# Another layout of one slot's hand-written order: MoE fills counted by their length, phase transposes later, score steps further apart

## The chip, the cores and the metric

The kernel runs on one core of one Trainium2 chip. The metric is device microseconds (us) of one execution. Of the kernel before, three runs gave 1795.08 us as median, 1794.04 the lowest and 1795.53 the highest.

## The reference, cut to what matters

A gated linear recurrence over 768 positions (4 batches, 8 heads, head size 48) feeds a gated MoE layer (384 to 1536 and back), and that a second one (384 to 768 and back) that takes the largest of three products. All is float32; there are 3072 tokens of 384 features.

```python
a_n = a * (np.minimum(mag, 0.999) / (mag + 1e-6))     # a = a_re + i a_im, mag = |a|
for t in range(S):
    state = a_n[t][:, None] * state                  # complex, D x D for each head
    state += k[t] (outer) v[t]                         # into the real part
    y[t] = q[t] @ real(state)
x  = silu(y @ w_gate) * (y @ w_val) @ w_out            # "MoE 1", y as 3072 x 384
x2 = maximum(maximum(x @ w1, x @ w2), x @ w3) @ w_out2 # "MoE 2"
```

## The kernel before, in words

**Slots and tiles.** The recurrence is cut into 16 slots: for each of 4 batches two units of 384 positions, and in each unit two quads of four heads. Two slots, one after the other, complete a unit, which is a tile of 384 tokens for the MoE layers. The first two slots stand alone (`early_slot`, not touched by the change). In the 14 others the recurrence of a new slot is interleaved with the MoE work of the tile that was completed before: an even slot ("slot A") opens with the transposes of the finished tile (`first`, three groups on TensorE at L543, copied to `xT` by ScalarE at L681) and carries the MoE fills 0 to 24, an odd slot ("slot B") carries fills 25 to 47. After the last slot the last tile's fills run alone. Twelve of the 14 slots stand in a loop over batches that has four slots in its body (A, B, A, B).

**Fills.** A fill is one group of matmuls into one of four PSUM banks (`moe_fill`, L404 to L434). Fills 0 to 23 are gate and value blocks (L411, three products of 384 columns), 24 to 26 the output of MoE 1 (L418, twelve products each), 27 to 44 the three branches of MoE 2 (L425, three products each), 45 to 47 its output (L432, six products each). In float32 each product stands as two matmuls in the trace, so a fill of three products is a row of x6. ScalarE empties a bank by Silu or copy, VectorE by multiply or maximum.

**The attention steps of a slot.** On TensorE: `T0` to `T8` transpose the rotated keys, the decays and the rotated queries (L467); each is copied out by ScalarE (L659) from one of two PSUM banks, so `T(i)` waits for the copy of `T(i-2)`. `S0` to `S15` are the score steps (L493, twelve matmuls of 64 columns, or shorter forms at the end): eight levels, two head pairs, level c and pair hd in step 2c+hd. From level 1 on, a step waits for VectorE's update of the keys and queries of the same level and pair (`update`, L768 to L785); VectorE's own step S(i) makes the update for level c, pair hd and then drains the scores of the step before. `K0` to `K2` transpose the keys again, `U` makes the state's increments, `Y0` and `Y1` the output.

**The phases of the next slot.** Beside this, the decays of the next slot are prepared. ScalarE squares them (`a0`, L623), VectorE adds (`d0`, `d1`), ScalarE makes a reciprocal root by Ln, Exp and Square (`a1`, L630 to L634, each of the first two with a table load), VectorE refines it (`d2`, L826 and L828; `d3`, L830 and L833, where the first instruction raises `rho_ready`). That releases GpSimd (`slot`, L1004): it normalises (L293, L294), runs a chain of eleven complex products (L299 to L304) and raises `local_ready`. TensorE's step `bp` waits for that (L438) and transposes the last column (L442); ScalarE copies it (L645), GpSimd scans it (L327 to L330) and raises `bp_ready`. TensorE's step `pre` waits for that (L447) and transposes it back (L451); ScalarE copies it (L650); VectorE multiplies it in (`c0`, L856; `c1`, L860; `c2`, L862 and L863) and raises `u_ready`. GpSimd then rotates keys and queries (L339), which `T0` and `T6` of the next slot wait for, and which free the buffers for the loads of the slot after.

**What sets the order.** Every engine runs its instructions in the order of the program, and that order is written by `plan` (L85). It has a list of places for the attention steps, in units of one fill, adds the fills of the slot at their own places, and sorts. TensorE and ScalarE take the sorted list as it is; VectorE takes it with the fills placed 1.15 later (`LAG`; 0.3 for fills 43 and 44). GpSimd's order (L992) and the load queue's are written apart and aren't touched. In the kernel before, fill number i of a slot stands at place i + 0.5, whatever its length.

Of the kernel before, what the change touches and what calls it, by code (L numbers as in the profile page):

```python
# [27 lines left out]
B, H, S, D = 4, 8, 768, 48  # L28
# [18 lines left out]
KM, K1, K2 = DM // P, DF1 // P, DF2 // P  # L47
TOK = 384
TILES = UNITS
LEVELS = 8  # L50
# [7 lines left out]
F_O1 = 2 * K1  # L58
F_W = F_O1 + KM
F_O2 = F_W + 3 * K2  # L60
# [21 lines left out]
EARLY_AHEAD = ("a0", "d0", "d1", "a1", "d2", "d3", "a2")  # L82


def plan(moe, lag=0.0):  # L85

    att = [(1.1 + 0.25 * i, ("T", i)) for i in range(9)]
    att += [(3.6 + 0.9 * i, ("S", i)) for i in range(2 * LEVELS)]
    att += [(18.55, "end"), (19.6, ("K", 0)), (19.7, ("K", 1)), (19.8, ("K", 2)), (20.7, "U"), (22.7, ("Y", 0)),
            (23.7, ("Y", 1))]
    att += [(3.2, "a1"), (5.2, "d2"), (6.2, "d3"), (6.21, "a2"), (7.2, "d4"), (8.2, "d5"), (9.2, "d6"),
            (11.4, "bp"), (17.2, "pre"), (17.3, "c0"), (18.27, "c1"), (19.24, "c2"),
            (21.5, "a0"), (22.9, "d0"), (22.91, "d1")]
    steps = [(at, ("att", a)) for at, a in att]
    for i, f in enumerate(moe):

        steps.append((i + 0.5 + (min(lag, 0.3) if F_O2 - 2 <= f < F_O2 else lag), ("moe", f)))
    return [x for _, x in sorted(steps, key=lambda x: x[0])]


# [20 lines left out]
def program(nc, q, k, v, a_re, a_im, wg, wv, wo, w1, w2, w3, wo2, out):  # L125
    ctx = ExitStack()
    with ctx:
# [275 lines left out]
        def _(pe):  # L403
# [145 lines left out]
            def slot(b, p, moe):  # L549
                if p % QUADS == 0:  # L550
                    first(b, p)
                for kind, a in plan(moe):
                    if kind == "moe":
                        moe_fill(b, p // QUADS - 1, a)
                    elif has(b, p, a):
                        step(b, p + (a in AHEAD), a)
# [19 lines left out]
        def _(act):  # L576
# [107 lines left out]
            def slot(b, p, moe):  # L684
                if p % QUADS == 0:
                    first(b, p)
                for kind, a in plan(moe):
                    if kind == "moe":
                        moe_fill(b, p // QUADS - 1, a)
                    elif has(b, p, a):  # L690
                        step(b, p + (a in AHEAD), a)
# [24 lines left out]
        def _(dve):  # L716
# [214 lines left out]
            def slot(b, p, moe):  # L931
                for kind, a in plan(moe, LAG):
                    if kind == "moe":
                        moe_fill(b, p // QUADS - 1, a)
                    elif has(b, p, a):
                        step(b, p + (a in AHEAD), a)
# [125 lines left out]
```

How the kernel before makes its waits and increments, by code:

```python
        def wait(eng, s, value):  # L227
            if not isinstance(value, int) or value > 0:
                eng.wait_ge(s, value)
# [31 lines left out]
        def last_y(eng, b, p):  # L262
            if isinstance(b, int) and b == 0 and p == 0:
                return
            for f in (TR_Y, TR_Y + 1):
                eng.wait_ge(tr_filled[f % 2], tr_value(b, p - 1, f))
# [38 lines left out]
        def phase_start(eng, link, gate, b, p):  # L306
            if not is_early(b, p):
                eng.wait_ge(u_ready, per_slot(b, p, 1, 1 - QUADS))
                eng.sem_inc(gate, 1)
            W = bp[:, quad_of(p)]
            link(eng.tensor_copy(W[:, :, 0:HQ], W[:, :, P:P + HQ] if unit_of(p) else bp_one[:]))
# [53 lines left out]
            def load_v(b, p):  # L366
                src = v.rearrange("b h (u n s) d -> u s (b h) n d", u=UNITS, s=CH)[unit_of(p)]
                rows = [src[:, bass.ds(b * H + (p // SLOTS * H + quad_of(p) * HQ + h), 1)].rearrange(
                    "s o n d -> s (o n) d") for h in range(HQ)]
                if p > 0:
                    for f in (TR_Y, TR_Y + 1):
                        sp.wait_ge(tr_filled[f % 2], tr_value(b, p - 1, f))
                        sp.sem_inc(sp_gate, 1)
                for h in range(HQ):
                    dst = vc[:, h // HG, h % HG * NU:(h % HG + 1) * NU, :]
                    sp.dma_start(dst, rows[h]).then_inc(ld_v, 16)
# [27 lines left out]
            def moe_fill(b, t, f):  # L404
                bank = f % 4
                pe.wait_ge(mo_drained[bank], mo_value(b, t, f))
                if f < F_O1:
```

## Time and profile before

| | |
|---|---|
| median of three runs | 1795.08 us |
| the profiled execution | 1792.56 us |
| its span, first to last instruction | 1790.7 us |
| mean granted TensorE clock | 0.919 |
| TensorE busy with matmuls | 1601.8 us |
| VectorE busy | 864.6 us |
| GpSimd busy | 615.4 us |
| ScalarE busy | 409.7 us |
| DMA, mean over the span | 23 GB/s |

Rows of a timeline give start, duration, engine, line, operation, output and inputs, shape and count; in square brackets stand the idle time just before on that engine and what ended it. "POOLq L1010" is GpSimd's signal at L1010 (`local_ready`). The rows of waits give total, number and the longest. PEclk is the granted TensorE clock: 1.00 is 2.4 GHz, 0.50 is 1.2 GHz, and a value between is a stretch that holds both. A matmul's end is modelled and overlaps the next start, so lengths are best read from start to start.

### The profile page before, as it was taken

What the parts mean: (1) busy time and instruction counts of PE and PEld (TensorE: products, weight loads), DVE (VectorE), ACT (ScalarE), POOL (GpSimd) and SP (SyncE); (2) the same over time, 40 slices, a digit from 0 to 9 for tenths busy, and PEclk for the clock granted to TensorE, in tenths of its full rate; (3) what the DMA queues carried; (4) which work ended last, traced back from release to release, by engine and by line L of the source; (5) the groups of instructions that cost most, each with busy time, mean ns of one, the idle gap of its engine ahead of it and who ended that gap; (6) DMA issues with size and microseconds to landing.
All of it is one profiled execution on the core that took longest, in us unless ns stands there. A gap on an engine that the chain in (4) does not pass through costs nothing.

```text
span 1790.7 us, 23552 instructions
## 1 busy us (share of the span) xinstructions
PE 1601.8 (89%) x8328; PEld 1124.7 (63%) x8328; DVE 864.6 (48%) x1532; ACT 409.7 (23%) x670; POOL 615.4 (34%) x981
## 2 busy tenths in 40 slices
PE   0688889999898989999899898989989898999999
PEld 0578666656566666666666566666666666666655
DVE  6778463654616464273645536265451736434001
ACT  2330411314122141212313050131413123110100
POOL 1413081452617254071723607154360816300000
PEclk9755689998999998998999988999899999999999
DMA  8000101010010100001010010101001010000000
GB/s 310 27 21 1 33 1 34 1 34 14 1 34 1 49 1 27 8 1 47 1 34 1 1 48 1 34 1 40 8 1 33 1 47 0 8 0 6 9 0 14
DMA packets 42735, 41.75 MB, mean 23 GB/s; under 512 B 27120, under 2 KB 32496, under 8 KB 42608
## 3 DMA queue, kind: packets, MB, share of 16 engines
q1 hardware_dynamic: 39152, 35.40, 6.4%
q10 hardware_dynamic: 3456, 4.72, 0.7%
q8 instruction: 72, 1.18, 0.3%
q14 instruction: 55, 0.45, 0.1%
HBM read 35.39 MB, written 4.72 MB: 22 GB/s over the span
## 4 chain that ended last, share of the span: by engine, by line
PE 37%; issue 28%; POOL 20%; DVE 9%; ACT 2%; DMA 2%; POOLq 1%; SPq 0%; DVEq 0%; ACTq 0%
PE mo L425 10%; PE mo L411 10%; PE sc L493 8%; POOL chain_tmp L299 6%; POOL un L304 4%; POOL un L303 4%; PE mo L418 3%; DMA un<-in_a_im_dram 2%; PE mo L432 2%; POOL q L339 2%; POOL un L293 1%; POOL un L294 1%; DVE QT L785 1%; POOL tmp L339 1%; DVE AT L807 1%
## 5 line engine op out<-in xcount | busy, mean ns | idle before, releaser
L493 PEld LDWEIGHTS sc<-QT,KT 96*128 96x128 f32 (+1 forms) x2688 | 339.1, 203 | 99.8 <-DVE KT L779 34.5
L493 PE MATMUL sc<-QT,KT 96*128 96x64 f32 (+1 forms) x2688 | 346.2, 286 | 24.9 <-DVE KT L779 17.7
L425 PE MATMUL mo<-x2T,w_sb 128*128 128x384 f32 x864 | 314.2, 507 | 0.7 <-ACT x2T L589 0.7
L293 POOL TENSOR_TENSOR un<-un,tmp 128x576 f32<-128x576 f32 x14 | 27.7, 1978 | 653.6 <-DVE tmp L830 653.6
L411 PE MATMUL mo<-xT,wg_sb 128*128 128x384 f32 x576 | 225.4, 531 | 5.1 <-ACT xT L681 3.9
L411 PE MATMUL mo<-xT,wv_sb 128*128 128x384 f32 x576 | 219.5, 520 | 0.0
L425 PEld LDWEIGHTS mo<-x2T,w_sb 128*128 128x128 f32 x864 | 160.3, 196 | 91.6 <-issue 8.6
L807 DVE COPY_PREDICATED AT<-masks,sc 128x384 f32<-128x384 uint32 x192 | 123.0, 641 | 145.8 <-PE sc L493 145.6
L418 PE MATMUL mo<-h,wo_sb 128*128 128x384 f32 x576 | 188.7, 487 | 0.0
L411 PEld LDWEIGHTS mo<-xT,wg_sb 128*128 128x128 f32 x576 | 112.2, 205 | 73.8 <-issue 19.4
L418 PEld LDWEIGHTS mo<-h,wo_sb 128*128 128x128 f32 x576 | 108.4, 190 | 72.6
L411 PEld LDWEIGHTS mo<-xT,wv_sb 128*128 128x128 f32 x576 | 110.2, 203 | 62.0 <-issue 9.1
L748 DVE TENSOR_TENSOR h<-h,mo 128x384 f32<-128x384 f32 x96 | 52.6, 548 | 197.3 <-PE mo L411 193.5
L584 ACT ACTIVATE h<-mo 128x384 f32<-128x384 f32 x96 | 46.9, 489 | 354.1 <-PE mo L411 354.1
L785 DVE TENSOR_TENSOR QT<-QT,MB 96x384 f32<-96x384 f32 x192 | 126.8, 660 | 0.0
L784 DVE TENSOR_TENSOR KT<-KT,MB 96x384 f32<-96x384 f32 x192 | 121.1, 631 | 9.7 <-DVE h L748 1.4
L900 DVE TENSOR_TENSOR MB<-MT 96x768 f32<-96x768 f32 x16 | 15.5, 970 | 221.8 <-ACT MT L659 221.8
L299 POOL TENSOR_TENSOR chain_tmp<-un 128x192 f32<-128x192 f32 x154 | 111.4, 724 | 12.1
L432 PE MATMUL mo<-wo_sb,h 128*128 128x384 f32 x288 | 96.5, 490 | 6.7 <-DVE h L760 6.7
L339 POOL TENSOR_TENSOR tmp<-kn,un 128x576 f32<-128x576 f32 x26 | 36.0, 1404 | 172.6 <-DVE un L863 172.6
L760 DVE TENSOR_TENSOR h<-h,mo 128x384 f32<-128x384 f32 x96 | 52.6, 548 | 79.1 <-PE mo L425 78.9
L304 POOL TENSOR_TENSOR un<-chain_tmp 128x48 f32<-128x48 f32 x154 | 87.4, 568 | 0.0
(126 smaller groups left out, 1852.6 us busy)
## 6 DMA issues: line engine op xcount, KB each, us to landing
kn<-in_k_dram SPq DMA_DIRECT2D x16, 288.0 KB, 4.2
qn<-in_q_dram SPq DMA_DIRECT2D x16, 288.0 KB, 4.2
vc<-in_v_dram SPq DMA_DIRECT2D x64, 72.0 KB, 2.2
out_dram<-o_sb ACTq DMA_DIRECT2D x24, 192.0 KB, 1.9
un<-in_a_re_dram SPq DMA_DIRECT2D x15, 288.0 KB, 3.2
un<-in_a_im_dram SPq DMA_DIRECT2D x15, 288.0 KB, 3.2
w_sb<-in_moe_w_dram SPq DMA_DIRECT2D x3, 1152.0 KB, 15.3
wg_sb<-in_moe_w_gate_dram SPq DMA_DIRECT2D x1, 2304.0 KB, 10.6
```

What stands on the lines that cost most here:

```text
L299: link(eng.tensor_tensor(t[:].rearrange("x (c e) d -> x c e d", c=2), un[:, :, j - 1:j, :].to_broadcast([P, 2, 2, D]), un[:, :, j, :].rear ...
L303: eng.tensor_tensor(un[:, 0, j, :], t[:, 0], t[:, 3], ALU.subtract)
L304: link(eng.tensor_tensor(un[:, 1, j, :], t[:, 1], t[:, 2], ALU.add))
L339: ins = eng.tensor_tensor(dst[:, :, c, :], src[:], un[:, c], ALU.mult)
L411: last = nc.tensor.matmul(mo[bank][:, 0:TOK], w[:, c, g * P:(g + 1) * P], xT[:, c, :], start=c == 0, stop=c == KM - 1)
L418: last = nc.tensor.matmul(mo[bank][:, 0:TOK], wo_sb[:, g, m * P:(m + 1) * P], h1[:, g, :], start=g == 0, stop=g == K1 - 1)
L425: last = nc.tensor.matmul(mo[bank][:, 0:TOK], w3_sb[i][:, c, g * P:(g + 1) * P], x2T[:, c, :], start=c == 0, stop=c == KM - 1)
L432: last = nc.tensor.matmul(mo[bank][:, 0:DM], h2[:, g, n * P:(n + 1) * P], wo2_sb[:, g, :], start=g == 0, stop=g == K2 - 1)
L493: last = nc.tensor.matmul(sc[0:m, hd, n * HALF:(n + 1) * HALF], KT[:, lo:lo + m], rhs, start=True, stop=True)
L784: nc.vector.tensor_tensor(Kl, Kl, right, ALU.mult)
L785: nc.vector.tensor_tensor(Qr, Qr, left, ALU.mult).then_inc(leveled, 1)
L807: nc.vector.copy_predicated(dst, mask, src).then_inc(sc_drained[hd], 1)
```

## The change

`plan` alone is changed. A fill now stands at the middle of its length, counted in fills of three products: fills 24 to 26 have length 4, fills 45 to 47 length 2, all others 1. A slot A is then 28 long and a slot B 32, where they were 25 and 23. The transposes `T0` to `T8` stand from 0.3 in steps of 0.35 (before from 1.1 in steps of 0.25), the score steps from 3.9 in steps of 1.05 (before from 3.6 in steps of 0.9), `bp` at 13.0 (11.4), `pre` at 18.6 (17.2), `c0` to `c2` at 18.7, 19.6, 20.5 (17.3, 18.27, 19.24), `d3` and `a2` at 5.9 and 5.91 (6.2 and 6.21), and the steps of the slot's end later by 1.4 to 3.

```diff
+def length(f):
+    return K1 / KM if F_O1 <= f < F_W else K2 / KM if f >= F_O2 else 1.0
...
-    att = [(1.1 + 0.25 * i, ("T", i)) for i in range(9)]
-    att += [(3.6 + 0.9 * i, ("S", i)) for i in range(2 * LEVELS)]
-    att += [(18.55, "end"), (19.6, ("K", 0)), (19.7, ("K", 1)), (19.8, ("K", 2)), (20.7, "U"), (22.7, ("Y", 0)),
-            (23.7, ("Y", 1))]
-    att += [(3.2, "a1"), (5.2, "d2"), (6.2, "d3"), (6.21, "a2"), (7.2, "d4"), (8.2, "d5"), (9.2, "d6"),
-            (11.4, "bp"), (17.2, "pre"), (17.3, "c0"), (18.27, "c1"), (19.24, "c2"),
-            (21.5, "a0"), (22.9, "d0"), (22.91, "d1")]
+    att = [(0.3 + 0.35 * i, ("T", i)) for i in range(9)]
+    att += [(3.9 + 1.05 * i, ("S", i)) for i in range(2 * LEVELS)]
+    att += [(20.9, "end"), (21.9, ("K", 0)), (22.0, ("K", 1)), (22.1, ("K", 2)), (23.1, "U"), (25.1, ("Y", 0)),
+            (26.1, ("Y", 1))]
+    att += [(3.2, "a1"), (5.2, "d2"), (5.9, "d3"), (5.91, "a2"), (7.2, "d4"), (8.2, "d5"), (9.2, "d6"),
+            (13.0, "bp"), (18.6, "pre"), (18.7, "c0"), (19.6, "c1"), (20.5, "c2"),
+            (24.5, "a0"), (25.5, "d0"), (25.51, "d1")]
     steps = [(at, ("att", a)) for at, a in att]
-    for i, f in enumerate(moe):
-        steps.append((i + 0.5 + (min(lag, 0.3) if F_O2 - 2 <= f < F_O2 else lag), ("moe", f)))
+    start = 0.0
+    for f in moe:
+        late = min(lag, 0.3) if F_O2 - 2 <= f < F_O2 else lag
+        steps.append((start + length(f) / 2 + late, ("moe", f)))
+        start += length(f)
     return [x for _, x in sorted(steps, key=lambda x: x[0])]
```

The orders that follow (m is a fill), as far as the prediction speaks of them:

```
TensorE, A before: m0 T0 T1 m1 T2 T3 T4 T5 m2 T6 T7 T8 m3 S0 S1 m4 S2 m5 S3 ... S7 m10 S8 bp m11 S9 ... S14 m16 S15 pre m17 m18 m19 K U
TensorE, A after:  T0 m0 T1 T2 T3 m1 T4 T5 T6 m2 T7 T8 m3 S0 m4 S1 m5 S2 m6 S3 ... m11 S8 m12 bp S9 ... S12 m16 m17 S13 m18 S14 pre m19 S15 m20 m21 K
TensorE, B before: m25 T0 T1 m26 T2 T3 T4 T5 m27 T6 T7 T8 m28 S0 S1 m29 S2 m30 S3 ... S8 bp m36 S9 ... K m45 U m46 m47 Y0 Y1
TensorE, B after:  T0 T1 T2 T3 T4 m25 T5 T6 T7 T8 S0 S1 S2 m26 S3 S4 m27 S5 m28 S6 ... S8 m31 bp S9 ... S13 m37 S14 pre m38 S15 m39 m40 K m41 U m42 m43 Y0 m44 Y1 m45 m46 m47
VectorE, B before: S0 S1 m28 d2 S2 m29 d3 S3 S4 d4 ... S15 c0 m41 c1 end m43 c2 m44 U d0 d1
VectorE, B after:  S0 S1 d2 d3 S2 S3 d4 S4 d5 S5 d6 S6 ... S14 c0 c1 S15 m37 c2 m38 end m40 U m41 m43 d0 d1 m44
```

On VectorE in slot A the same two places read `m3 S1 d2 d3 S2` (before `S1 m3 d2 S2 d3`) and `S14 m17 c0 c1 S15 c2` (before `S15 c0 c1 end`).

## Rows read from the trace of the kernel before

**Rows 1.** The page's first part: busy time of each engine

```profile
PE 1601.8 (89%) x8328; PEld 1124.7 (63%) x8328; DVE 864.6 (48%) x1532; ACT 409.7 (23%) x670; POOL 615.4 (34%) x981
```

**Rows 2.** Who waited for whom, whole span: total us, times, longest us

```profile
PE tr L442 <- POOLq L1010: 58.4, 13, 5.0
...
PE mo L432 <- DVE h L760: 6.7, 7, 1.0
```

**Rows 3.** Timeline of TensorE, the opening of one slot A

```profile
620.96 1.54 PE L543 MATMUL tr<-ident,y_sb 128*128 128x128 f32 x6 [1.54 <-issue]
...
624.41 4.20 PE L411 MATMUL mo<-xT,wg_sb 128*128 128x384 f32 x6 [0.65 <-ACT xT L681]
...
632.18 0.60 PE L467 MATMUL tr<-ident,tmp 128*96 128x128 f32 x4
```

**Rows 4.** Timeline of TensorE, the middle of the same slot A

```profile
640.27 2.79 PE L493 MATMUL sc<-QT,KT 96*128 96x64 f32 x24
642.90 2.15 PE L411 MATMUL mo<-xT,wg_sb 128*128 128x384 f32 x6
645.75 1.55 PE L493 MATMUL sc<-QT,KT 96*128 96x64 f32 x12 [0.69 <-DVE KT L779]
...
672.39 0.59 PE L442 MATMUL tr<-ident,un 128*48 128x128 f32 x2 [4.74 <-POOLq L1010]
...
682.30 2.79 PE L493 MATMUL sc<-QT,KT 96*128 96x64 f32 x24
...
696.10 0.32 PE L451 MATMUL tr<-ident,bp 48*128 48x48 f32 x2
```

**Rows 5.** Timeline of TensorE, the middle of the slot B before it

```profile
535.58 2.10 PE L425 MATMUL mo<-x2T,w_sb 128*128 128x384 f32 x6
...
542.99 1.55 PE L493 MATMUL sc<-QT,KT 96*128 96x64 f32 x12 [0.70 <-DVE KT L779]
...
547.30 1.55 PE L493 MATMUL sc<-QT,KT 96*128 96x64 f32 x12 [0.76 <-DVE KT L779]
...
570.10 0.59 PE L442 MATMUL tr<-ident,un 128*48 128x128 f32 x2 [4.15 <-POOLq L1010]
...
576.29 2.15 PE L425 MATMUL mo<-x2T,w_sb 128*128 128x384 f32 x6
```

**Rows 6.** Timeline of TensorE after the same wait in an earlier slot B

```profile
360.61 0.52 PE L442 MATMUL tr<-ident,un 128*48 128x128 f32 x2 [4.15 <-POOLq L1010]
...
364.45 1.45 PE L493 MATMUL sc<-QT,KT 96*128 96x64 f32 x12
```

**Rows 7.** Stretches of 2 us: length, busy by engine, then PEclk, DMA share, GB/s

```profile
620.00:622.00 2.00, 1.04 (x5) 1.04 (x6) 0.00 (x0) 0.00 (x0) 0.00 (x0) 0.53 0.45 88
670.00:672.00 2.00, 0.00 (x0) 0.00 (x0) 0.00 (x0) 0.00 (x0) 1.76 (x6) 0.83 0.00 0
680.00:682.00 2.00, 2.00 (x6) 1.04 (x5) 1.85 (x3) 0.00 (x0) 1.92 (x4) 0.61 0.00 0
```

**Rows 8.** Timeline of VectorE: the phase steps among the score steps

```profile
541.10 0.76 DVE L826 SCALAR_TENSOR_TENSOR tmp<-tmp 128x576 f32<-128x576 f32 x1 [0.92 <-ACT tmp L634]
...
545.60 1.64 DVE L779 TENSOR_TENSOR KT<-KT,MT 96x384 f32<-96x384 f32 x1
...
696.80 1.43 DVE L856 TENSOR_TENSOR tmp<-un,pre_sb 128x576 f32<-128x576 f32 x2 [2.10 <-ACT pre_sb L650]
...
699.72 0.56 DVE L784 TENSOR_TENSOR KT<-KT,MB 96x384 f32<-96x384 f32 x1
```

**Rows 9.** Timeline of GpSimd: start of the chain, end of the scan

```profile
646.91 1.98 POOL L293 TENSOR_TENSOR un<-un,tmp 128x576 f32<-128x576 f32 x1 [40.69 <-DVE tmp L830]
...
688.96 0.19 POOL L330 TENSOR_TENSOR bp<-bp_tmp 48x4 f32<-48x4 f32 x1
```

**Rows 10.** Groups by line on ScalarE: busy us, mean ns | idle before

```profile
L630 ACT ACT_TABLE_LOAD x16 | 20.5, 1283 | 4.3 <-DVE un L863 3.3 <-DVE h L863 0.7
L632 ACT ACT_TABLE_LOAD x16 | 20.5, 1283 | 0.3
```

## The prediction

> **What bounds the kernel now.** The page's busy times first: TensorE works 1601.8 us of the span, no other engine half of it [rows 1]. So a change of order pays where TensorE stands idle or runs at its lower clock. The list of waits names the largest idle: thirteen times TensorE sits at `bp` until GpSimd has ended its chain, 58.4 us in all [rows 2]. The timeline of a slot A shows one, 4.74 us [rows 4], that of a slot B 4.15 us [rows 5]; the other score steps wait 0.7 or 0.76 us at S2 and S3. The clock shows the second loss: in the wait of slot A it falls to half towards 671.3 (0.83 in the stretch 670 to 672) [rows 7], some 3.7 us after TensorE went idle, and is back at 681.2 (0.61 in 680 to 682). At the opening of slot A it falls as early as 620.1 (0.53), though TensorE was idle for 1.5 us only [rows 3]; before that it had done `Y0` and `Y1`, small matmuls. TensorE in steady state has little other idle time. So I follow, for TensorE, what each moved step now stands behind.
>
> **Part by part.** Fills cost 1.95 to 2.0 us at the full clock, S0 and S1 together 2.63 (640.27 to 642.90) [rows 4], a transposing step 0.45 (0.60 with its modelled end) [rows 3].
>
> *The wait at `bp`, slot A.* T8 ends one fill before S0, at 638.3. GpSimd starts 8.6 later and `bp` runs 25.5 after that [rows 4, 9]. `d3` now stands ahead of S2's update and drain on VectorE, two instructions of about half a microsecond (one such takes 0.56) [rows 8], so GpSimd starts about 1.0 us sooner, and `bp` could run 33.1 after T8. TensorE came to it 29.35 after T8 (672.39 less 4.74) [rows 4]. It now has two more fills ahead of it (m11, m12: 3.9) and waits 0.9 more at S2 (below): 34.1. No wait is left, by 1 us. *Slot B:* there fill m26 with its length of four stands inside, and TensorE arrives far later than GpSimd. Gain 58.4.
>
> *The clock behind it.* From 672.39 to 682.30 lie `bp`, two fills and a score step, 5.6 us at the full clock: 4.3 lost [rows 4]. In slot B 570.10 to 576.29 against 3.65: 2.5 lost [rows 5]; an earlier slot B 3.84 against 2.3: 1.5 [rows 6]. I take 2.7 for the thirteen, 35; bounds 20 and 56.
>
> *The opening of slot A* (six of these, and the last tile's). Fills 45 to 47, 12 us of dense matmuls, now stand between `Y1` and the transposes. From Y1's end at 619.4 to the end of m1 at 632.18 are 12.8 us [rows 3]; the transposes with their copies (3.0 at the full clock), T0, T1 and two fills make 7.8. So 4.9 gained there if the clock holds. The row shown has a longer wait than others must have; I take 4.0, so 28. Bounds: 5 in all, if the clock falls still; 34.
>
> *The end of slot B.* m45 no longer follows the fill whose maximum it needs: 6.7 gained [rows 2].
>
> *A new wait at S2, slot B.* Now T5 to T8, S0, S1, S2 follow each other with no fill between. S2 needs VectorE's update, which stands behind `d2` and `d3`; `d2` waits for ScalarE's `a1`, and that is queued behind the copy of T8. `d2` starts 5.5 after T8 (535.58 to 541.10) [rows 5, 8]; `d2` and `d3` are four instructions of at most 0.76, 2.9 with gaps; the update takes 1.64 right behind `d3`, beside GpSimd's L293 (the row of 545.60). S2 can start 10.1 after T8, and TensorE has S0 and S1 for that time: 7.5 idle, in place of 0.70 and 0.76 [rows 5]. Queued behind it is m26. Six slots (the last has no next phase) at 6.0: 36 lost. An idle time longer than at `bp` drops the clock each time; m26 then starts slow: 3.0 each, between 1.5 and 4.3 as above, 18 lost.
>
> *S2 in slot A.* Ahead of it lie three fills, S0 and S1, 8.5 of the same 10.1: 1.6 in place of 0.69 [rows 4]. Seven: 6 lost.
>
> *A new wait at S15.* `pre` moves ahead of S15 on TensorE, `c0` and `c1` ahead of S15's update on VectorE. `c0` starts 0.70 after `pre` (696.10 to 696.80) [rows 4, 8], the next update 3.62 after it (699.72), and takes 1.0: S15 can start 4.7 after `pre`, where TensorE has `pre` and one fill, 2.2. It waits 2.5, with two fills queued behind, in thirteen slots: 32.5 lost. Does the clock fall? It did after 1.5 idle behind small matmuls and after 4.2; here 2.5 stand between fills. I let it fall in about half, 14 lost; bounds 0 (it holds) and 56 (4.3 each). `pre` itself waits for nothing new: the scan ends 16.8 after `bp` [rows 9], TensorE now needs about 18.
>
> *Small.* T0 to T4 stand together in slot B and wait for each other's copies: 0.4 in each slot, 5 lost. Behind m26, VectorE has `d5` and `d6` closer together: 2.5 lost. `Y0` in slot A has one fill behind `U` instead of two; the update it waits for is about as long: 1 lost, a fill each if that cover is gone. The later `c2` delays GpSimd's rotations, the loads behind them on the load queue, and `a0`, `d0`: all hidden, since a fill of length four (A) or three of two (B) now end the slot; gone, it would cost T0 a wait as long as the delay, some 3 us. The output DMAs that ScalarE issues for fills 45 to 47 now stand before the copies of the opening; that is inside the 3.0.
>
> *Sum:* -58.4 - 35 - 28 - 6.7 + 36 + 18 + 6 + 32.5 + 14 + 5 + 2.5 + 1 = -13 us. Against the profiled execution's 1792.56 that is 1779.5; it stood 2.5 below the median of the runs, so 1782, and I say 1783.
>
> *A rule against the rows.* In both new waits at S2, `a1` is the longest piece, and the rows show a table load of 1283 ns at both Ln and Exp, 16 of each [rows 10]. The Trainium skill (ScalarE: Activation LUTs, section "Table sets: the hidden batching unit") says Ln followed by Exp needs one load, as one set holds both. By that `a1` would be 1.3 shorter and the sum some 16 us lower, 1767; the trace doesn't bear it out, so it gets no chance of its own.
>
> **The rivals.**
> *The clock holds at S15.* Each such idle time is shorter than the one that `bp` had before the clock fell, and has a fill before it. Against it: the fall after 1.5 us at the opening. Then the 14 go: -27, 1768.
> *The clock falls at every S15, dearly* (the slower side). Place: fills m20 and m21 behind S15; price: up to the 4.3 of the longest row in place of a mean of 1.1. All thirteen at 4.0 make 52 for 14: +25, 1820. It decides from a mean of 2.3 on. For it: the opening's fall; against it: dense fills on both sides.
> *The change doesn't do what it says: `bp` still waits in slot A.* The margin is 1 us out of 34. If TensorE loses less at S2 or GpSimd's chain gets slower, 1 us of wait and something of the clock stay in seven slots, about 13 us: no change, 1795. In slot B nothing speaks for it.
>
> **How the numbers follow.** Forecast 0.52, its own range 1772 to 1790; clock holds 0.17; slower 0.18; wait stays 0.13. Most of the sum is a balance of large terms (128 gained, 115 lost), so the range is wide: 1760 to 1808 takes in the first rival, the third and the nearer half of the slower one. Runs of this kernel tell 0.2% (3.6 us) from no change. Faster: the forecast but for its edge, and the first rival, 0.67; slower 0.19; same 0.14.
>
> **What would show it.** In the changed profile: no wait for L1010 at L442; in slot B one wait of about 6.6 us of TensorE at the third score step, ended by VectorE's L779, with half clock on m26; in 13 slots some 2.5 us before the last score step, ended by L785; fill 0 of slot A at 2 us instead of 4.2. Wrong would be: waits at L442 in slot A of more than 1 us, half clock at the opening as before, or S2 in slot B without its wait.

## The result and the profile after

The changed kernel takes **1847.2 us** (median of four runs, 1844.4 to 1853.2), the kernel before 1794.84 beside it: a ratio of 1.0296 (95% interval 1.0274 to 1.0318). The prediction had said 1783 with a range of 1760 to 1808; the slowest of its rivals stood at 1820. The profiled execution took 1846.26 us with a span of 1844.4, 53.7 more than before; the granted clock has a mean of 0.912.

The lines of the code stand 8 lower in the changed kernel (L501 was L493). The page's first part, against [rows 1]: TensorE's busy time is 7 us more, VectorE's 54 more, and no engine has more instructions.

```profile
PE 1608.5 (87%) x8328; PEld 1127.1 (61%) x8328; DVE 918.9 (50%) x1532; ACT 412.6 (22%) x670; POOL 610.5 (33%) x981
```

The list of waits, whole span, answers to [rows 2] (L450 was L442, L511 the `K` step of L503).

```profile
PE sc L501 <- DVE KT L787: 55.6, 15, 6.4
PE sc L501 <- DVE QT L793: 36.6, 27, 2.3
PE tr L511 <- DVE QT L793: 35.1, 15, 3.9
...
PE tr L551 <- ACT xT L689: 12.9, 7, 3.8
```

The wait for GpSimd's L1010 at `bp` is gone altogether. Four other waits have come: score steps that wait for VectorE's update at S2 (L787) and at S15 (L793), the transposes `K` that wait for the last update, and the opening of slot A, whose third transpose waits for ScalarE's copy. The first two had been forecast. The third, 35 us, had not.

Where the 53.7 us came from can be added up from TensorE's own rows, from the first opening of a slot A to the end: the idle time between its matmuls, and the matmul time that lies in stretches granted at half clock (half of it counts as lost: a fill at half clock takes 4.20 us in [rows 3], another 2.15 in [rows 4]). Idle time went from 107.6 to 151.8 us (+44.2), half-clock time from 139.3 to 162.6 (+11.7 lost), the number of such stretches from 21 to 37. Together that is +56, 2 more than the span shows. In the table each "wait" is net of what the same step waited before, and each "clock" is half of the half-clock time at and behind the step.

| term | predicted | measured |
|---|---|---|
| wait at `bp` | -58.4 | -58.4 |
| clock behind it | -35 | -37 |
| opening of slot A | -28 | -15 |
| m45 at the end of slot B | -6.7 | -6 |
| S2 and S3, slot B: wait, clock | +36, +18 | +28, +26 |
| S2, slot A: wait, clock | +6, 0 | +7, +12 |
| S15: wait, clock | +32.5, +14 | +28.5, +20.5 |
| `K0`: wait, clock | not in the sum | +33.4, +11.9 |
| the rest: T steps, S0, d5 and d6, Y0 | +8.5 | +5 |
| sum | -13 | +56 |

TensorE in the same slot A as [rows 4]: S2 and its fill, `bp`, `pre`, S15 and its fill, `K0`.

```profile
666.09 1.64 PE L501 MATMUL sc<-QT,KT 96*128 96x64 f32 x12 [1.72 <-DVE KT L787]
667.52 3.79 PE L419 MATMUL mo<-xT,wg_sb 128*128 128x384 f32 x6
...
690.82 0.38 PE L450 MATMUL tr<-ident,un 128*48 128x128 f32 x2
...
709.00 0.32 PE L459 MATMUL tr<-ident,bp 48*128 48x48 f32 x2
...
713.70 0.91 PE L501 MATMUL sc<-QT,KT 96*64 96x64 f32 x12 [2.25 <-DVE QT L793]
714.54 3.60 PE L419 MATMUL mo<-xT,wg_sb 128*128 128x384 f32 x6
...
722.58 0.87 PE L511 MATMUL tr<-ident,KT 96*128 96x96 f32 x8 [2.21 <-DVE QT L793]
```

`bp` waits for nothing. The fills behind S2 and S15 take 3.8 and 3.6 us where a fill takes 2: behind either wait the clock has fallen. The stretches of 2 us show it (columns as in [rows 7]), first behind S2, then behind S15.

```profile
668.00:670.00 2.00, 2.00 (x4) 1.01 (x3) 1.93 (x4) 0.66 (x1) 1.84 (x4) 0.50 0.00 0
714.00:716.00 2.00, 2.00 (x14) 1.30 (x13) 1.91 (x4) 0.00 (x0) 0.38 (x1) 0.80 0.00 0
716.00:718.00 2.00, 2.00 (x5) 1.07 (x4) 1.93 (x2) 0.00 (x0) 2.00 (x2) 0.50 0.00 0
```

TensorE in a slot B, which answers to [rows 5]: S0 with S1, S2, the long fill m26, S15, `K0`.

```profile
757.18 3.23 PE L501 MATMUL sc<-QT,KT 96*128 96x64 f32 x24 [0.67 <-ACT QT L667]
...
766.44 2.82 PE L501 MATMUL sc<-QT,KT 96*128 96x64 f32 x12 [6.02 <-DVE KT L787]
769.06 10.03 PE L426 MATMUL mo<-h,wo_sb 128*128 128x384 f32 x24
...
820.69 1.30 PE L501 MATMUL sc<-QT,KT 96*64 96x64 f32 x12 [2.18 <-DVE QT L793]
...
830.05 0.88 PE L511 MATMUL tr<-ident,KT 96*128 96x96 f32 x8 [2.77 <-DVE QT L793]
```

S2 waits 6.0 us, and S2 and m26 run slow behind it; S1 too is at half clock from 759.6 on (0.89 in the stretch 758 to 760), ahead of the wait. Why does `K0` wait? VectorE and GpSimd in the same slot B, from `c0` to the last update:

```profile
816.69 1.43 DVE L864 TENSOR_TENSOR tmp<-un,pre_sb 128x576 f32<-128x576 f32 x2 [2.80 <-ACT pre_sb L658]
...
819.61 0.56 DVE L792 TENSOR_TENSOR KT<-KT,MB 96x384 f32<-96x384 f32 x1
...
821.49 0.74 DVE L870 TENSOR_TENSOR un<-un,tmp 128x576 f32<-128x576 f32 x1
822.15 0.74 DVE L871 TENSOR_TENSOR un<-un,tmp 128x576 f32<-128x576 f32 x1
...
823.51 1.38 DVE L792 TENSOR_TENSOR KT<-KT,MB 96x384 f32<-96x384 f32 x1
824.81 1.76 DVE L793 TENSOR_TENSOR QT<-QT,MB 96x384 f32<-96x384 f32 x1
826.50 1.75 DVE L792 TENSOR_TENSOR KT<-KT,MB 96x384 f32<-96x384 f32 x1
828.17 1.75 DVE L793 TENSOR_TENSOR QT<-QT,MB 96x384 f32<-96x384 f32 x1
```

```profile
823.07 3.09 POOL L347 TENSOR_TENSOR tmp<-kn,un 128x576 f32<-128x576 f32 x2 [7.61 <-DVE un L871]
826.12 3.38 POOL L347 TENSOR_TENSOR q<-qn,un 128x576 f32<-128x576 f32 x2
```

L871 is the end of `c2`, which releases GpSimd's rotations. In the changed order `c2` stands ahead of `end`, the four last updates, so the four rotations run beside the four updates. An update that takes 0.56 alone (819.61) takes 1.38 to 1.76 beside them: 6.4 us for the four in place of 2.2. They end at 829.9, and `K0`, which needs them, starts at 830.05. So it is in all 13 slots: 52 updates of 1.37 to 1.76 us. Before the change `end` stood ahead of `c2`, and no update ran beside a rotation. `c2` itself (821.49, 822.15) also stands ahead of `end` now and takes 1.3 us there. Worked out from these rows, the stretch of 4.2 us is the larger part: without it `K0` would not wait its 2.8 us, while without `c2`'s own 1.3 us some 1.5 of the wait would stay.

### The profile page after: what moved, and what is told of

It reads as the page before. It is cut to its first block, busy times and chain, and to the rows that moved or that the text cites. A ratio compares the mean times of both kernels' runs of the same rounds, so it can differ in the third digit from the quotient of the medians.

```text
span 1844.4 us, 23550 instructions
## 1 busy us (share of the span) xinstructions
PE 1608.5 (87%) x8328; PEld 1127.1 (61%) x8328; DVE 918.9 (50%) x1532; ACT 412.6 (22%) x670; POOL 610.5 (33%) x981
## 4 chain that ended last, share of the span: by engine, by line
PE 71%; DVE 16%; ACT 6%; issue 5%; POOL 0%; ACTq 0%; DMA 0%; DVEq 0%; SPq 0%; POOLq 0%
PE mo L419 17%; PE mo L433 13%; PE sc L501 13%; PE mo L426 11%; PE mo L440 5%; DVE QT L793 3%; PE tr L475 3%; PE tr L537 2%; PE sc L522 2%; PE tr L539 2%; DVE KT L792 1%; DVE KT L787 1%; PE tr L511 1%; DVE un L868 1%; ACT L638 1%
## 5 line engine op out<-in xcount | busy, mean ns | idle before, releaser
L501 PEld LDWEIGHTS sc<-QT,KT 96*128 96x128 f32 (+1 forms) x2688 | 343.2, 204 | 159.9 <-DVE KT L787 61.1
L501 PE MATMUL sc<-QT,KT 96*128 96x64 f32 (+1 forms) x2688 | 348.6, 286 | 98.3 <-DVE KT L787 55.6
L433 PE MATMUL mo<-x2T,w_sb 128*128 128x384 f32 x864 | 321.2, 518 | 0.7 <-ACT x2T L597 0.7
L419 PE MATMUL mo<-xT,wg_sb 128*128 128x384 f32 x576 | 232.9, 546 | 0.6 <-issue 0.6
L419 PE MATMUL mo<-xT,wv_sb 128*128 128x384 f32 x576 | 207.7, 497 | 0.0
L426 PE MATMUL mo<-h,wo_sb 128*128 128x384 f32 x576 | 205.4, 517 | 0.0
L426 PEld LDWEIGHTS mo<-h,wo_sb 128*128 128x128 f32 x576 | 115.8, 204 | 78.3 <-issue 13.6
L793 DVE TENSOR_TENSOR QT<-QT,MB 96x384 f32<-96x384 f32 x192 | 160.7, 837 | 0.0
L792 DVE TENSOR_TENSOR KT<-KT,MB 96x384 f32<-96x384 f32 x192 | 141.1, 735 | 10.2 <-DVE h L768 1.8
L307 POOL TENSOR_TENSOR chain_tmp<-un 128x192 f32<-128x192 f32 x154 | 99.8, 648 | 12.1
L606 ACT COPY h<-mo 128x384 f32<-128x384 f32 x48 | 23.0, 479 | 335.9 <-PE mo L433 335.9
L806 DVE TENSOR_TENSOR AT<-sc,masks 128x384 f32<-128x384 f32 x64 | 35.5, 555 | 100.4 <-PE sc L501 100.3
```

The source lines that it names most:

```text
L307: link(eng.tensor_tensor(t[:].rearrange("x (c e) d -> x c e d", c=2), un[:, :, j - 1:j, :].to_broadcast([P, 2, 2, D]), un[:, :, j, :].rear ...
L419: last = nc.tensor.matmul(mo[bank][:, 0:TOK], w[:, c, g * P:(g + 1) * P], xT[:, c, :], start=c == 0, stop=c == KM - 1)
L426: last = nc.tensor.matmul(mo[bank][:, 0:TOK], wo_sb[:, g, m * P:(m + 1) * P], h1[:, g, :], start=g == 0, stop=g == K1 - 1)
L433: last = nc.tensor.matmul(mo[bank][:, 0:TOK], w3_sb[i][:, c, g * P:(g + 1) * P], x2T[:, c, :], start=c == 0, stop=c == KM - 1)
L501: last = nc.tensor.matmul(sc[0:m, hd, n * HALF:(n + 1) * HALF], KT[:, lo:lo + m], rhs, start=True, stop=True)
L792: nc.vector.tensor_tensor(Kl, Kl, right, ALU.mult)
```

## The experiments

Each was timed beside the kernel before, and the ratio is to that. All work out the whole reference.

**1. `c2` behind `end`.** The changed kernel with one step moved:

```diff
-            (13.0, "bp"), (18.6, "pre"), (18.7, "c0"), (19.6, "c1"), (20.5, "c2"),
+            (13.0, "bp"), (18.6, "pre"), (18.7, "c0"), (19.6, "c1"), (20.95, "c2"),
```

> Edit of the changed kernel: VectorE's step c2 stands at 20.95, behind the last score updates (end), not at 20.5 ahead of them. Theory: c2 releases GpSimd's rotations, these run beside the four last updates and stretch them (0.55 us to 1.75 us each in the changed kernel's trace), and K0 waits for them, 33 us in 13 slots, with 7 falls of the clock behind it (12 us). With c2 behind them the updates take 0.55 again, the wait at K0 is gone: 1847 - 45 = about 1802 us. Rival: K0 is late because S15 is late (2.2 us at c0 and c1): then the wait at K0 stays at 1.5 us or more and the time at 1837 or above.

Measured 1789.0 us (1783 to 1792), ratio 0.9971 (0.9960 to 0.9982): 58 us less than the changed kernel, 13 more than expected. The groups by line, where the mean of one stands behind the comma:

```profile
L793 DVE TENSOR_TENSOR QT<-QT,MB 96x384 f32<-96x384 f32 x192 | 129.5, 675 | 0.0
L792 DVE TENSOR_TENSOR KT<-KT,MB 96x384 f32<-96x384 f32 x192 | 116.5, 607 | 10.2 <-DVE h L768 1.8 <-DVE h L756 0.6
...
L511 PE MATMUL tr<-ident,KT 96*128 96x96 f32 x192 | 24.0, 266 | 5.0 <-ACT KN L671 3.3 <-DVE QT L793 1.7
```

The wait of `K0` on the update falls from 35.1 to 1.7 us, and the same two groups of updates stood in the changed kernel at

```profile
L793 DVE TENSOR_TENSOR QT<-QT,MB 96x384 f32<-96x384 f32 x192 | 160.7, 837 | 0.0
L792 DVE TENSOR_TENSOR KT<-KT,MB 96x384 f32<-96x384 f32 x192 | 141.1, 735 | 10.2 <-DVE h L768 1.8 <-DVE h L756 0.6
```

So 56 us of VectorE's time were the rotations beside them. The wait at S15 is the same as in the changed kernel (28.5 us in thirteen), so the rival, in which `K0` is late because S15 is, is refuted. Half-clock stretches go from 37 to 27 and give back 21 us, not the 12 behind `K0` alone: behind the same wait of 1.7 us at S2 of slot A the clock now falls in four of seven slots, where it fell in seven. One step of the order, moved by 0.45 of a fill, is worth the whole loss of the change.

**2. S2 behind fill 26.** The changed kernel, S2 alone:

```diff
-    att += [(3.9 + 1.05 * i, ("S", i)) for i in range(2 * LEVELS)]
+    att += [(3.9 + 1.05 * i + 0.05 * (i == 2), ("S", i)) for i in range(2 * LEVELS)]
```

> Edit of the changed kernel: S2 at 6.05 instead of 6.0, so that in slot B fill 26 (7.7 us) stands ahead of S2; slot A keeps its order. Theory: the six waits of 6 us at S2 in slot B and the half clock behind them (26 us) are what fill 26 would have covered; S3 and S4 now follow S2 at once and wait about 1.5 us for VectorE. 1847 - 50 = about 1797. Rival: VectorE's work between a1 and S5 is what limits there, so the wait only moves on to S4 and S5, 4 us or more each, and the clock falls there: 1822 or above.

Measured 1812.6 (1811 to 1822), ratio 1.0125 (1.0096 to 1.0154): 35 us of the 50 expected. TensorE in slot B:

```profile
749.38 9.22 PE L426 MATMUL mo<-h,wo_sb 128*128 128x384 f32 x24
758.44 2.79 PE L501 MATMUL sc<-QT,KT 96*128 96x64 f32 x24
...
762.49 2.82 PE L501 MATMUL sc<-QT,KT 96*128 96x64 f32 x12 [1.25 <-DVE QT L793]
```

The wait of 6 us is gone; one of 1.25 stands at S4, so the rival's waits of 4 us did not come. Idle time falls by 29 us, but the clock gives back only 5. m26 still needs 9.2 us for its 24 matmuls, against 8 at the full clock: in six of seven slots B the clock falls in S1, behind the transposes and S0, where no wait is longer than 0.67 us, and in all seven it falls at S4. So the long wait was not the clock's only cause there.

**3. The whole phase behind `end`.** The changed kernel, with `pre` and `c0` to `c2` moved past S15:

```diff
-            (13.0, "bp"), (18.6, "pre"), (18.7, "c0"), (19.6, "c1"), (20.5, "c2"),
+            (13.0, "bp"), (19.7, "pre"), (20.91, "c0"), (20.92, "c1"), (20.95, "c2"),
```

> Edit of the changed kernel: pre at 19.7 (behind S15 on TensorE), c0, c1 and c2 at 20.91, 20.92 and 20.95 (behind the last updates on VectorE). Theory: the wait at S15 (28.6 us, 20.5 of clock) comes from c0 and c1 ahead of its update, that at K0 (33.4 and 12) from c2 ahead of the last ones; both go: 1847 - 94 = about 1753. Rival: the later c2 delays the rotations and the loads behind them, a0 comes late, and Y or m45 waits for it, 3 us a slot: 1790.

Measured 1772.6 (1769 to 1778.5), ratio 0.9877 (0.9861 to 0.9893): midway between the forecast and the rival. The waits at S15 and `K0` are gone, and a new one came at `Y0` of slot A, seven times, since VectorE's states (L934) now stand behind the phase's products:

```profile
909.91 0.65 PE L537 MATMUL tr<-vc,AT 128*128 128x48 f32 x4 [1.41 <-DVEq L934]
```

It costs 9.8 us and, as the clock falls behind four of them, 12 more. That the later `c2` would make `Y` or m45 wait was the rival's idea; m45 waits 2 us in all, and `Y0` waits for VectorE's own order.

**4. `bp` alone.** The kernel before, with `bp` one fill later:

```diff
-            (11.4, "bp"), (17.2, "pre"), (17.3, "c0"), (18.27, "c1"), (19.24, "c2"),
+            (12.45, "bp"), (17.2, "pre"), (17.3, "c0"), (18.27, "c1"), (19.24, "c2"),
```

> Edit of the kernel before: bp at 12.45 instead of 11.4, so one fill and S9 more stand ahead of it, nothing else. Theory: that cover of 3.3 us is what the wait lacked: 13 waits of 4.5 us become 1.2 (58 to 16 us), the clock holds behind most (37 us to 10 or less), pre waits 0.7 more (9 us): 1795 - 60 = about 1735. Rival: the wait moves to pre, since the scan takes 16.8 us from bp on, and the clock falls there: 1770 or above.

Measured 1731.5 (1728.7 to 1732.8), ratio 0.9649 (0.9633 to 0.9665). What remains of the wait at `bp`, and a new one at `pre`:

```profile
PE tr L451 <- POOL bp L330: 16.1, 12, 1.5
PE tr L442 <- POOLq L1010: 15.9, 13, 1.8
```

The gain of 62 us is more than the 27 us of idle time saved, since half-clock time fell from 139 to 72 us. The largest reason for the change thus needed one number.

**5 and 6. The two halves of the change.** The fills by length with the steps at their old places, and the steps at their new places with fill i at i + 0.5.

```diff
-        steps.append((i + 0.5 + (min(lag, 0.3) if F_O2 - 2 <= f < F_O2 else lag), ("moe", f)))
+        steps.append((start + length(f) / 2 + late, ("moe", f)))
+        start += length(f)
```

> One part of the change alone: fills placed by their length, all attention steps at their old places. Slot A's order is then that of the kernel before; slot B has S0, S1, S2 and S3, S4, S5 with no fill between, and fills 43 to 47 behind Y1. Theory (the length alone makes the bunching in slot B): bp waits 4.7 us in slot A as before and not in slot B (-25 and -13 of clock), S2 waits 4.8 us there with half clock behind it and S4 and S5 1.5 each (+45), the opening gains about 15: about 1797 us, and no wait at S15 or K0, since pre, c0 to c2 and end keep their old order. Rival (the waits at S15 and K0 come with longer slots, not with the places): 1840.

Measured 1806.6 (1804 to 1811.5), ratio 1.0071 (1.0051 to 1.0090). `bp` in slot A waits as before (33.6 us in seven), in slot B no longer; what came in its place in slot B:

```profile
530.78 2.83 PE L501 MATMUL sc<-QT,KT 96*128 96x64 f32 x12 [3.69 <-DVE KT L787]
...
548.14 2.13 PE L501 MATMUL sc<-QT,KT 96*128 96x64 f32 x12 [1.53 <-DVE QT L793]
```

These are S2 and S5. Nothing waits for an update at S15 or `K0`, so the rival, in which longer slots bring those waits, is refuted. The time is 10 us above what was expected: the clock falls at S2 and once more at S5, 22 and 26 us lost in six slots.

```diff
+    att = [(0.3 + 0.35 * i, ("T", i)) for i in range(9)]
+    att += [(3.9 + 1.05 * i, ("S", i)) for i in range(2 * LEVELS)]
...
+            (13.0, "bp"), (18.6, "pre"), (18.7, "c0"), (19.6, "c1"), (20.5, "c2"),
```

> The other part alone: attention steps at their new places, fills by number as before. Theory: bp's wait goes (-58 and -37 of clock), S2 waits 1.7 in both kinds of slot with a fall behind it (+30), S15 waits 2.2 with a fall (+50), K0 waits in slot A, where two short fills cover it (+23), and not in slot B, where two fills of length two do; Y0 in slot B follows U at once and waits 3 us (+20): about 1815 us, slower than before. Rival (the length does all the harm): 1740.

Measured 1841.4 (1836 to 1845), ratio 1.0266 (1.0248 to 1.0283): a clear miss by 26 us. The waits:

```profile
PE sc L493 <- DVE QT L785: 36.0, 26, 2.6
PE sc L493 <- DVE KT L779: 31.8, 15, 3.1
...
PE tr L529 <- DVEq L926: 17.6, 9, 2.1
PE tr L503 <- DVE QT L785: 17.1, 9, 2.2
```

S15 and `K0` wait here too. What had not been seen is the end of slot B: with its places beyond the last fill, `U`, `Y0` and `Y1` stand together, `Y0` waits about 2 us, and the small matmuls of both `Y` run at half clock each time: 54 us lost behind seven falls. So the new places carry most of the harm of the change. The length alone makes the kernel slower too, by 11 us (waits and falls of the clock at S2 and S5 in slot B), and yet it saves the places from this last loss: the two parts don't simply add up.

**7. `bp`, `pre` and the phase, from the kernel before.**

```diff
-    att += [(18.55, "end"), (19.6, ("K", 0)), (19.7, ("K", 1)), (19.8, ("K", 2)), (20.7, "U"), (22.7, ("Y", 0)),
+    att += [(18.4, "end"), (19.6, ("K", 0)), (19.7, ("K", 1)), (19.8, ("K", 2)), (20.7, "U"), (22.7, ("Y", 0)),
...
-            (11.4, "bp"), (17.2, "pre"), (17.3, "c0"), (18.27, "c1"), (19.24, "c2"),
+            (12.55, "bp"), (17.55, "pre"), (18.42, "c0"), (18.44, "c1"), (19.24, "c2"),
```

> Edit of the kernel before: bp at 12.55 (two fills and S9 later), pre at 17.55 (one fill later), end at 18.4 ahead of c0 and c1 at 18.42 and 18.44, c2 stays. Theory: the 16 us that bp and the 16 us that pre still wait with bp at 12.45 go, and no update stands behind c0 to c2, so none waits at K0: 1731 - 30 = about 1702. Rival: pre later makes u_ready, the rotations and the loads late, and the opening or Y waits for them: 1725.

Measured 1732.9 (1732 to 1738), ratio 0.9664 (0.9648 to 0.9681): a miss, no better than run 4. `bp` has no wait, but `pre` has:

```profile
PE tr L451 <- POOL bp L330: 30.0, 13, 2.6
```

GpSimd's scan needs its 16.8 us after `bp` [rows 4, 9]; `pre` had been moved by less than `bp`.

**8. The same, with `Y0` and `Y1` together.**

```diff
-    att += [(18.4, "end"), (19.6, ("K", 0)), (19.7, ("K", 1)), (19.8, ("K", 2)), (20.7, "U"), (22.7, ("Y", 0)),
-            (23.7, ("Y", 1))]
+    att += [(18.4, "end"), (19.6, ("K", 0)), (19.7, ("K", 1)), (19.8, ("K", 2)), (20.7, "U"), (22.45, ("Y", 0)),
+            (22.48, ("Y", 1))]
```

> As the kernel with bp at 12.55 and pre at 17.55, and Y0 and Y1 at 22.45 and 22.48, so that fill 47 stands between Y1 and the opening of slot A, and in slot A three fills behind Y1. Theory: TensorE comes to the opening's transposes from dense matmuls and keeps its clock (26 us of clock in the kernel before), Y0 waits up to 1 us for VectorE: about 1680. Rival: the opening still waits for ScalarE's copies behind fill 47's and the clock falls all the same: 1700.

Measured 1757.3 (1756 to 1759), ratio 0.9792 (0.9776 to 0.9808): a miss in sign, 24 us more than run 7. The fills were to stand ahead of the opening, to keep the clock up for it. TensorE at the end of a slot B, behind `Y1` (at L529 to L531), and at the opening:

```profile
602.10 6.72 PE L432 MATMUL mo<-wo_sb,h 128*128 128x384 f32 x12
...
613.10 0.55 PE L543 MATMUL tr<-ident,y_sb 128*128 128x128 f32 x3 [3.62 <-ACT xT L681]
```

Six products, twelve matmuls in the trace, take 6.72 us, about 4 at the full clock. TensorE was not idle in `Y0` and `Y1` of slot B, and the clock fell in `Y1` all the same. In slot A, where `Y0` waits 0.5 to 1.1 us in most cases, it fell there too: 13 of the 14 slots in all, 3.4 us lost each. And the opening, now reached sooner, waits for ScalarE as in the changed kernel.

**9. The kernel before, mended by what was learnt.**

```diff
-    att += [(18.55, "end"), (19.6, ("K", 0)), (19.7, ("K", 1)), (19.8, ("K", 2)), (20.7, "U"), (22.7, ("Y", 0)),
-            (23.7, ("Y", 1))]
+    att += [(18.4, "end"), (19.6, ("K", 0)), (19.7, ("K", 1)), (19.8, ("K", 2)), (20.45, "U"), (21.45, ("Y", 0)),
+            (22.45, ("Y", 1))]
...
+            (12.55, "bp"), (18.55, "pre"), (18.6, "c0"), (18.62, "c1"), (19.24, "c2"),
```

> The kernel before with bp at 12.55, pre at 18.55 (behind two more fills, so that GpSimd's scan of 16.8 us fits between), end at 18.4, c0 and c1 at 18.6 and 18.62 behind it, U at 20.45, and Y0 and Y1 at 21.45 and 22.45, each with a fill behind it. Theory: the 30 us at pre of the kernel with bp at 12.55 go; Y0 and Y1 no longer stand together, so the clock holds at the opening (26 us), U and Y0 wait about 1 us each in slot A (+15): 1733 - 40 = about 1690. Rival: waits at U and Y0 on VectorE are longer and bring the clock down there: 1725.

Measured 1707.4 (1704 to 1711), ratio **0.9509** (0.9487 to 0.9531), the fastest of all, though 17 us above what was expected. The clock's mean is 0.950, no fall is left at `Y0` or `Y1`, and two of the waits left are

```profile
PE tr L543 <- ACT xT L681: 12.9, 7, 3.7
...
PE tr L451 <- POOL bp L330: 4.7, 7, 0.7
```

**10. The changed kernel, mended likewise.**

```diff
+    att += [(3.9 + 1.05 * i + 0.05 * (i == 2), ("S", i)) for i in range(2 * LEVELS)]
...
+    att += [(3.2, "a1"), (5.2, "d2"), (6.3, "d3"), (5.95, "a2"), (7.2, "d4"), (8.2, "d5"), (9.2, "d6"),
+            (13.4, "bp"), (19.7, "pre"), (20.91, "c0"), (20.92, "c1"), (20.95, "c2"),
```

> The changed kernel with every wait that was named taken out at once: S2 at 6.05 (fill 26 covers it in slot B), d3 at 6.3 behind S2 on VectorE and a2 at 5.95 (S2 in slot A), pre at 19.7 and c0 to c2 at 20.91 to 20.95 behind S15 and the last updates, bp at 13.4 one score step later. Theory (the list of causes is complete): of the 1772 us with the phases behind the end, 27 go with S2 in slot B and half its clock, 25 with S2 in slot A: about 1710. Rival (something unnamed holds the changed kernel back, the longer opening or the bunched steps): 1750 or above.

Measured 1729.3 (1727 to 1734), ratio 0.9646 (0.9627 to 0.9664): midway between what was expected and the rival, so the list of causes was not complete. Eight numbers take 118 us from the changed kernel. Idle time is then 65.8 us, as in run 9 (67.9); what is left between the two is in the main the clock, half-clock time of 97 against 43 us. Half of the 97 lies at S4 in slot B, where TensorE waits 1.26 us behind m26, S2 and S3. In S1, where the clock fell in run 2, it doesn't fall here, though TensorE's order and waits up to S4 are the same.

## Why the prediction was wrong

**The step that failed** stands under "Small": "The later `c2` delays GpSimd's rotations, the loads behind them on the load queue, and `a0`, `d0`: all hidden". It asked who waits for the rotations, and not what runs beside them. `c2` is later in the slot, yet ahead of `end` in VectorE's order; what it releases collides with the last updates, and `K0` is late. Predicted: nothing; no rival has `K0` in it either. Measured: 33.4 us of wait in 13 slots and 11.9 of clock. Run 1 undoes this alone and gains 58, run 3 too takes the wait away. The row was there: the prediction itself read an update of 1.64 us beside GpSimd's L293 [rows 8], took it for the cost at S2, and did not ask where else the two would meet.

What the rows show of this meeting is that both slow down: the update from 0.56 to 1.75 us, and GpSimd's rotations in the mean from 1.40 and 1.44 us before the change to 1.56 and 1.71. The Trainium skill (SBUF — State Buffer, section "Who interferes with whom") says that a VectorE instruction with two inputs in SBUF contends with a GpSimd instruction that reads SBUF. These rows agree that the two contend. The section has no price for this pair; here an update takes three times as long.

**`bp`: right.** No wait is left in either slot (58.4), and the clock behind it gave back 37 where 35 were taken. The rival in which slot A still waits is refuted. GpSimd's chain ends there at 687.6, 3.2 us before TensorE comes to `bp` (690.82), where the working left 1 us; some 1.7 of that came from the clock's fall behind S2, which the working didn't have. Run 4 shows the larger part of the gain with `bp` alone.

**The opening: 28 predicted, 15 measured.** The clock was rightly seen: 28 us were lost there before and 7 after. But idle time rose from 10.9 to 17.8 us: TensorE comes sooner, and so waits for ScalarE's copy. At two of the openings, those at the end of the loop's body, the wait is long.

```profile
640.63 0.86 ACT L689 COPY xT<-tr 128x384 f32<-128x384 f32 x2 [3.38 <-issue]
```

```profile
641.16 0.90 PE L551 MATMUL tr<-ident,y_sb 128*128 128x128 f32 x3 [3.78 <-ACT xT L689]
...
862.00 0.55 PE L551 MATMUL tr<-ident,y_sb 128*128 128x128 f32 x3 [1.15 <-ACT xT L689]
```

ScalarE has 3.4 us there in which it waits for nothing that the profile shows; inside the loop's body (862.00) TensorE waits 1.15. The two long waits stand where the loop jumps back; behind its last round, where it doesn't, TensorE waits 1.14. That the loop's jump is the cause is argued from these places alone; no run took the loop away.

**S2 in slot B: right in place, the wait too large and the clock too small.** The working has 7.5 us of idle time there, 6.0 net of the 1.46 that S2 and S3 waited before; measured were 5.6 to 6.4, 6.1 in the mean, so 4.7 net and +28 in six slots. S2 does come about 10 us behind T8, as worked out; but S0 waits 0.67 of that time for ScalarE's copy (757.18), and in three of the slots S1 runs partly at half clock. The clock fell each time, at 3.7 to 4.0 where 3.0 was taken, and once more, without a wait at S2, in the last slot B; in three of the six it had fallen in S1 already, so that the wait is not its only cause. The piece that `a1` has in it bears out the rows of before: both table loads are there.

```profile
L638 ACT ACT_TABLE_LOAD x16 | 20.5, 1283 | 4.3 <-DVE un L871 3.3 <-DVE h L871 0.7
L640 ACT ACT_TABLE_LOAD x16 | 20.5, 1283 | 0.3
```

The Trainium skill (ScalarE: Activation LUTs, section "Table sets: the hidden batching unit") would have one load for Ln and Exp; the trace doesn't agree here either.

**S2 in slot A: the wait right, the clock not thought of.** 1.72 us against 1.6. The clock falls behind all seven, 1.7 us lost each: 12 us that the sum has at nothing.

**S15: right in mechanism.** 2.2 us thirteen times against 2.5. The clock fell behind 12 of 13, not half, but at 1.7 us each: 20.5 for 14. The rival in which the clock holds is refuted. The slower rival had the place right and the price wrong: it wanted 4.0 each.

So the sum of -13 missed by 69: 45 at `K0`, 13 at the opening, 12 at the clock of S2 in slot A, 8 at that of slot B, 6.5 at that of S15, less some 16 of terms that came out better, half of them the wait at S2 in slot B.

Two readings of the working are off without bearing on the sum. The stretch 680 to 682 at 0.61 puts the clock's return at 681.6, not 681.2; and the signs at its end have 6.6 us for S2 in slot B where the working gives 7.5.

## What to carry to other kernels

When a step that releases another engine is moved in a hand-written order, list what the released engine will then run beside, not only who waits for it: here four updates on VectorE beside four rotations on GpSimd cost 4.2 us in each slot. Price a new wait of TensorE with the clock behind it: at 32 of the 39 new waits at S2, S15 and `K0`, all of 1.7 us and more, the clock fell, at 1.7 us or more each. And test the pieces of a large reordering one by one: one number of the old list (`bp`) held most of the gain, and the rest of the new list held the loss.

## What the runs showed that was not expected

- The clock falls behind short waits even between dense fills: behind 1.7 us at S2 of slot A in seven of seven cases, behind 2.2 us at S15 in 12 of 13, at `K0` in 7 of 13. Each cost 1.7 us. It need not: in run 1 the same 1.7 us at S2 brought it down in four of seven.
- It also falls with no wait, on `Y0` and `Y1` back to back in slot B (run 8), and with none above 0.67 us on transposes with S0 and S1 (run 2, though not run 10): small matmuls kept TensorE busy and the granted clock still went to half.
- VectorE's update of two inputs took 0.56 us alone and 1.75 beside GpSimd's rotations, which themselves lost a tenth to a fifth.
- Where the loop jumps back ScalarE had 3.3 and 3.4 us of issue time at the opening, and TensorE waited 3.7 and 3.8 us for it. In the kernel before, TensorE's idle time at the same two openings was 1.9 us, most of it its own issue, against 0.5 at the others.
